# A two-layer feed-forward kernel: the second product with nine weight tiles a unit instead of ten, the low halves of the gate summed first

**Profile.** How to read it: one execution, slowest core, us unless ns; L and a number is a source line. 1 busy time by engine, 2 the same in 40 slices (tenths; PEclk the granted TensorE clock), 3 DMA queues, 4 the chain that set the end, 5 groups by cost and what they waited for, 6 DMA issues and landing times.

```text
span 1065.0 us, 22927 instructions
## 1 busy us (share of the span) xinstructions
PE 1060.6 (100%) x9728; PEld 1055.5 (99%) x9728; DVE 772.2 (73%) x932; ACT 638.6 (60%) x753; POOL 15.8 (1%) x23
## 2 busy tenths in 40 slices
PE   9999999999999999999999999999999999999998
PEld 8999999999999999999999999999999999999998
DVE  7866679888756637988876654898887664488777
ACT  8767765545566756454666566645465666564544
POOL 2300000000000000000000000000000000000000
PEclk9999999999999999999999999999999999999999
DMA  6510100001000000000110000000011000000000
GB/s 195 104 33 16 54 1 1 17 16 31 16 17 16 17 1 2 11 6 16 31 31 1 17 17 1 1 16 12 6 31 31 2 1 1 1 1 17 12 5 31
DMA packets 19571, 22.28 MB, mean 21 GB/s; under 512 B 3088, under 2 KB 14352, under 8 KB 19472
## 3 DMA queue, kind: packets, MB, share of 16 engines
q1 hardware_dynamic: 16992, 19.64, 6.4%
q0 software_dynamic: 2176, 0.79, 0.7%
q10 hardware_dynamic: 304, 0.40, 0.1%
HBM read 14.52 MB, written 6.29 MB: 20 GB/s over the span
## 4 chain that ended last, share of the span: by engine, by line
PE 100%; ACT 0%; issue 0%; DVE 0%
PE acc L871 51%; PE hid L851 47%; PE acc L1002 1%; PE acc L1009 0%; PE acc L980 0%; PE acc L851 0%; PE acc L968 0%; PE acc L971 0%; PE acc L970 0%; ACT stg L442 0%; DVE zero L545 0%
## 5 line engine op out<-in xcount | busy, mean ns | idle before, releaser
L851 PE MATMUL hid<-x,wi 64*128 64x512 f32 x4335 | 658.8, 376 | 0.0
L851 PEld LDWEIGHTS hid<-x,wi 64*128 64x128 f32 x4335 | 546.5, 186 | 0.8 <-ACT x L402 0.3
L871 PE MATMUL acc<-ghi,wo 64*128 64x512 f32 x3036 | 518.1, 376 | 0.0
L871 PE MATMUL acc<-glo,wo 64*128 64x512 f32 x2024 | 409.2, 376 | 0.0
L871 PEld LDWEIGHTS acc<-ghi,wo 64*128 64x128 f32 x3036 | 406.6, 186 | 0.5 <-issue 0.4
L664 DVE TENSOR_TENSOR glo<-g,ghi 128x1024 fp32r<-128x1024 f32 x214 | 261.3, 1221 | 188.9 <-ACT g L508 136.7
L508 ACT ACTIVATE g<-hid 128x1024 f32<-128x1024 f32 x213 | 217.4, 1020 | 163.8 <-PE hid L851 163.8
L871 PEld LDWEIGHTS acc<-glo,wo 64*128 64x128 f32 x2024 | 292.3, 186 | 0.5 <-DVE glo L653 0.4
L492 ACT ACTIVATE ghi<-hid 128x1024 fp32r<-128x1024 f32 x125 | 127.9, 1023 | 168.1 <-PE hid L851 167.8
L672 DVE SCALAR_TENSOR_TENSOR g<-hid,g 128x1024 f32<-128x1024 f32 x87 | 106.5, 1225 | 3.0
L670 DVE TENSOR_SCALAR g<-g 128x1024 f32<-128x1024 f32 x87 | 60.4, 694 | 60.6 <-ACT g L508 60.4
(11 more groups left out here) (90 smaller groups left out, 370.9 us busy)
## 6 DMA issues: line engine op xcount, KB each, us to landing
stg<-w_in SPq DMA_DIRECT2D x16, 256.0 KB, 3.4
outT<-stg SPq DMA_DIRECT2D x16, 256.0 KB, 2.0
xa<-x_rows SPq DMA_DIRECT2D x15, 259.0 KB, 3.0
stg<-w_out SPq DMA_DIRECT2D x16, 192.0 KB, 4.2
outT<-tail SPq DMA_DIRECT2D x16, 128.0 KB, 2.3
xb<-x_rows SPq DMA_DIRECT2D x30, 65.5 KB, 2.7
wo<-w_out POOLq DMA_DIRECT2D x4, 128.0 KB, 4.8
xa<-x_rows ACTq DMA_DIRECT2D x1, 259.0 KB, 2.7
```

Of the source, the lines that this page charges most:

```text
L851: return eng.matmul(hidden_part(u, t), wt, in_turn(mv), start=t == home and n == 0, stop=t == home and n == 4 if u < LAG else t != home an ...
L871: return eng.matmul(acc[s % 2][:, bank, :], wt[rows, 2 * j + t, cols], in_turn(mv), start=leads and j == 0 and n == 0, stop=not leads and ...
```

**Starting point.**

- time, median of 3: 1066.48 us (1066.27 to 1066.63)
- span of the profiled execution: 1065.0 us
- TensorE busy: 1060.6 us, 9728 matmuls
- VectorE busy: 772.2 us, 932 instructions
- ScalarE busy: 638.6 us, 753 instructions
- GpSimd busy: 15.8 us, 23 instructions
- granted clock of TensorE: 0.9 or more of full speed in every slice

**Reference program.**

```python
# x: (2, 4096, 192), weight: (8, 7), moe_w_in: (192, 2048), moe_w_out: (2048, 192), all float32
w = softmax(weight)                      # 8 heads, 7 taps
x = causal_7_tap_mix(x, w)               # each head's 24 channels with its own taps
h = x @ w_in;  x = (h * sigmoid(h)) @ w_out                               # first layer
h = x @ w_in2; out = where(h > 0, h, exp(min(h, 0)) - 1) @ w_out2         # second layer
```

**Modification.** The second product of a unit had ten tiles of 128 weight columns: for each of its two gate tiles, the high gate with 192 high and 192 low columns (six tiles in all), and the low gate with the high columns and, to fill the tile, the 64 low ones (four tiles). Now the output weights lie in 14 blocks of 64 columns, and a unit has nine tiles in three banks: six of the high gate, one of each low gate tile, and one of the sum of both, `gsum`. The sum meets high columns a of tile 0 and b of tile 1; what that has too much or too little is put right by difference blocks (the tile's own columns less those), which stand beside the high columns of 128 to 192 in the tiles of the single low gates. VectorE makes `gsum` (a 128x512 addition a unit, in the second layer in the period after the unit's own). A half matmul stream is 18 + 18 a unit, 18 slots with two abreast. The banks of a stage are three of a ring of four, and the parts are added up after the stage: ScalarE copies bank X into `main`, VectorE adds the upper half of it to bank Y as `tail`, ScalarE copies the lower half of Y into `main`, VectorE adds bank Z. The upper half of TensorE now runs seven slots ahead of the lower one. The second product comes three units behind up to unit 31 and four units behind from then on. One buffer of four chunks holds the inputs of both layers. All low weight parts of the first product are made on VectorE, those of the output weights on VectorE (256 columns) and GpSimd (four blocks, before made by accumulating DMAs for four pieces).

```diff
-    LAG = 3
     NG = 3
+    LEAD = 7
+    SHORT = 3
+    LONGER = GROUP * NPAIR
...
+    def second_of(u):
+        if u == LONGER:
+            return None
+        return u - SHORT if u < LONGER else u - SHORT - 1
     def evac_period(s, k):
-        return NPAIR * (s + 1) + LAG - 1 + (k if s < NSTAGE - 1 else 0)
-    LAST_PERIOD = evac_period(NSTAGE - 1, 0)
+        return NPAIR * (s + 1) - 1 + (SHORT - 1 if s < GROUP - 1 else SHORT) + k
+    LAST_PERIOD = NUNIT
...
+        wo = [sb(f"wo{l}", [P, NPAIR, NBLOCK * REST], F32R) for l in range(2)]
+        xs = sb("xs", [P, GROUP, 3, TOK], F32R)
+        xd = sb("xd", [P, GROUP // 2, TOK], F32R)
         ghi = sb("ghi", [P, NG, 2 * TOK], F32R)
         glo = sb("glo", [P, NG, 2 * TOK], F32R)
+        gsum = sb("gsum", [P, 2, TOK], F32R)
...
+        ring = ctx.enter_context(nc.psum_tensor("ring", [P, 4, TOK], F32))
...
+        def bank_x(s):
+            return ring[:, (0 - s) % 4, :]
+        def bank_y(s):
+            return ring[:, (1 - s) % 4, :]
+        def bank_z(s):
+            return ring[:, (2 - s) % 4, :]
...
+                    eng.wait_ge(s_woh, 2 * (q - NSTG + 1))
+                    eng.wait_ge(s_wol, q - NSTG + 1)
+                    eng.wait_ge(s_wod, 3 * (q - NSTG + 1))
+                w = out_rows(q)
+                eng.dma_start(stg_out(q, 0), w[:, 0, P:D]).then_inc(s_stgo[q % NSTG], 16)
+                eng.dma_start(stg_out(q, 1, 2), w[:, 0, 0:P]).then_inc(s_stgo[q % NSTG], 16)
+                eng.dma_start(stg_out(q, 3, 3), w[:, 1, :]).then_inc(s_stgo[q % NSTG], 16)
...
+            def differences(q):
+                eng.wait_ge(s_stgo[q % NSTG], 48 * (q // NSTG + 1))
+                eng.wait_ge(s_woh, 2 * (q + 1))
+                eng.tensor_tensor(wo_at(q, 13), stg_out(q, 3), wo_at(q, 10).bitcast(F32), ALU.subtract)\
+                   .then_inc(s_wod, 1)
+                eng.tensor_tensor(wo_at(q, 8), stg_out(q, 2), wo_at(q, 11).bitcast(F32), ALU.subtract)\
+                   .then_inc(s_wod, 1)
+                eng.tensor_tensor(two(wo_at(q, 3, 2), 1), two(stg_out(q, 2, 2), 1),
+                                  two(wo_at(q, 0, 8), 7).bitcast(F32), ALU.subtract).then_inc(s_wod, 1)
+            for q in range(3):
+                differences(q)
+            for u in range(NUNIT - 1):
...
+            def from_x(s):
+                eng.wait_ge(s_x, NPAIR * (s + 1))
                 if s:
-                    eng.wait_ge(s_tail, s)
-                eng.activation(swap[LOW, :], a[HIGH, 1, :], ACT.Copy).then_inc(s_swap, 1)
-                if layer(s) == 0:
-                    eng.activation(swap[HIGH, :], a[LOW, 1, :], ACT.Copy).then_inc(s_swap, 1)
+                    eng.wait_ge(s_first1, first_layer_before(s))
+                    eng.wait_ge(s_x2lo, 2 * first_layer_before(s))
+                if second_layer_before(s):
+                    eng.wait_ge(s_store, 32 * second_layer_before(s))
+                eng.activation(main[HIGH, :], bank_x(s)[LOW, :], ACT.Copy).then_inc(s_fromx, 1)
+                eng.activation(main[LOW, :], bank_x(s)[HIGH, :], ACT.Copy).then_inc(s_fromx, 1)
+            def from_y(s):
+                eng.wait_ge(s_tail, s + 1)
+                eng.activation(main[HIGH, :], bank_y(s)[LOW, :], ACT.Copy).then_inc(s_fromy, 1)
...
+            def silu_hi(u):
+                if u >= NG:
+                    eng.wait_ge(s_mm2, u - NG + 1)
+                eng.activation(ghi[:, u % NG, :], hidden(u), ACT.Silu).then_inc(s_ghi1, 1)
+            def take_x(u):
+                for s in range(NSTAGE - 1):
+                    if evac_period(s, 0) == u:
+                        from_x(s)
...
-                    if layer(u // NPAIR) == 0 and u >= 2:
-                        if u >= NG:
-                            eng.wait_ge(s_mm2, u - NG + 1)
-                        eng.activation(ghi[:, u % NG, :], hidden(u), ACT.Silu).then_inc(s_ghi1, 1)
+                    if layer(u // NPAIR) == 0 and 2 <= u < LONGER:
+                        silu_hi(u)
...
+                    if u >= LONGER:
+                        take_x(u)
                     if after_next(u):
                         gate_hi(u - 1)
+                    for s in range(NSTAGE - 1):
+                        if evac_period(s, 0) == u:
+                            from_y(s)
...
+            def gate_sum(u):
+                eng.wait_ge(s_glo, u + 1)
+                if u >= 2:
+                    eng.wait_ge(s_mm2, u - 1)
+                eng.tensor_tensor(gsum[:, u % 2, :], glo[:, u % NG, 0:TOK].bitcast(F32),
+                                  glo[:, u % NG, TOK:2 * TOK].bitcast(F32), ALU.add).then_inc(s_gsum, 1)
             def elu(u):
                 e = gate(u)
                 eng.wait_ge(s_fn, u + 1)
                 eng.tensor_scalar(e, e, 1.0, -1.0, ALU.min, ALU.add).then_inc(s_em1, 1)
+                take_tail(u)
                 eng.wait_ge(s_em1, urank(u))
...
+            def take_tail(u):
+                for s in range(NSTAGE - 1):
+                    if evac_period(s, 0) == u:
+                        sum_tail(s)
+            def sum_main(s):
+                eng.wait_ge(s_mm2, NPAIR * (s + 1))
+                eng.wait_ge(s_fromy, s + 1)
+                eng.wait_ge(s_fromx, 2 * s + 2)
+                eng.tensor_tensor(main[:, :], bank_z(s), main[:, :], ALU.add).then_inc(s_main, 1)
...
+                if 0 < u < NUNIT and not after_next(u) and (u < LONGER or layer(u // NPAIR)):
...
                             gate_low(u - 1)
+                            gate_sum(u - 1)
                     else:
-                        if u == hi_b_period(1, 0):
-                            conv_low_a(1)
-                            conv_low_b(1)
-                        if u:
+                        take_tail(u)
+                        if u == 0:
+                            first_gate()
+                        elif u < LONGER:
                             gate_low(u)
-                        else:
...
+                if LONGER <= u < NUNIT and layer(u // NPAIR) == 0:
+                    gate_sum(u - 1)
+                    gate_low(u)
+            sum_tail(NSTAGE - 1)
+            sum_main(NSTAGE - 1)
...
+            def x_free(s):
+                if s >= 2:
+                    eng.wait_ge(s_main, s - 1)
+                elif s == 1:
+                    eng.wait_ge(s_fn, 3)
+            def y_free(s):
+                if s:
+                    eng.wait_ge(s_fromx, 2 * s)
+            def z_free(s):
+                if s:
+                    eng.wait_ge(s_fromy, s)
+                else:
+                    eng.wait_ge(s_fn, 3)
...
+            def second(v, rows, bank, n, stop=False):
+                s, j = divmod(v, NPAIR)
...
+                to = [bank_x, bank_y, bank_z][bank](s)
...
+                k = [[9, 6, 12], [0, 11, 8], [2, 4, 10]][bank][n] * REST
+                if n < 2:
+                    mv = ghi[rows, v % NG, n * TOK:(n + 1) * TOK]
+                elif bank == 2:
+                    mv = gsum[rows, v % 2, :]
...
+                    t = 1 - bank
+                    mv = glo[rows, v % NG, t * TOK:(t + 1) * TOK]
+                return eng.matmul(to, wo[layer(s)][rows, j, k:k + P], in_turn(mv),
+                                  start=rows != LOW and j == 0 and n == 0, stop=stop)
...
+            def high_rows():
+                for u in range(SHORT, NUNIT + 1):
+                    v = second_of(u) if u < NUNIT else NUNIT - SHORT - 1
+                    if v is not None:
+                        s, j = divmod(v, NPAIR)
+                        gate_ready(v)
+                        for n in range(3):
+                            if n == 0 and j == 0:
+                                x_free(s)
+                            elif n == 0:
+                                eng.wait_ge(s_x, v)
+                            if n == 2:
+                                low_ready(v)
+                            last = second(v, HIGH, 0, n)
+                            if n == 2:
+                                last.then_inc(s_highx, 1)
+                            yield
+                        for n in range(3):
+                            if n == 0 and j == 0:
+                                y_free(s)
+                            elif n == 0:
+                                eng.wait_ge(s_y, v)
+                            last = second(v, HIGH, 1, n)
+                            if n == 2:
+                                last.then_inc(s_highy, 1)
+                            yield
+                        for n in range(3):
+                            if n == 0 and j == 0:
+                                z_free(s)
+                            elif n == 0:
+                                eng.wait_ge(s_mm2, v)
+                            if n == 2:
+                                eng.wait_ge(s_gsum, v + 1)
+                            last = second(v, HIGH, 2, n)
+                            if n == 2:
```

(227 more changed lines are left out.)

286 lines of the change are left out of this document (64 added, 222 removed).

**After the run.** New time over old: 1.0337, so slower.

| | before | after |
|---|---|---|
| time, median | 1066.38 us (1066.27 to 1066.63) | 1102.44 us (1101.58 to 1102.86) |
| ratio | | 1.0337, 95% interval 1.0322 to 1.0351 |

A forecast was written before the change was run, and what follows sets the result against it. TensorE was taken to bound the kernel, with VectorE setting the second layer's pace after the change: 1066.5 - 55.1 = 1011.4 us, plus 22.5 + 1 (second layer), 3 (loading) and 1 (evacuation), gave 1039 us, between 1021 and 1053.

The forecast's parts named there:

- First-layer groups have room: First-layer groups: VectorE has room for the added sums, so no loss was charged there.
- VectorE as the limit of the second layer: Second-layer groups: VectorE needs 132.7 us against TensorE's 124.0; three groups lose 7.5 us each, the last 1 us.
- the credit for buffers: Second-layer groups: the buffers of hidden tiles absorb about 1 us a group.
- The loading stretch: Weight loading, VectorE already busy: eight more sums, 5 us, and low parts made elsewhere before cost about 3 us.
- longer evacuation: End of the kernel: three banks are evacuated instead of two, plus 1 us.
- The rival that was named: Stage boundaries and second-layer units: bank chain holds TensorE 1 us at 31 boundaries, VectorE gaps 26 us; about 1096 us.
- the slot: TensorE: two half matmuls abreast take 0.2153 us; 19 slots a unit fall to 18, giving back 55.1 us over 256 units.

**Why the prediction was wrong.**

Forecast was 1039 us, 27 us faster; measured was 1102.4 us, 36 us slower. The forecast started from 1011.4 us, what is left if TensorE's 18 slots a unit are all that counts, and put 27.5 us on it. The runs put 91 us on it: 30.8 us for an input made a period later, 37.5 us for the sums, and 22.7 us that neither accounts for. So of the 63 us by which the forecast missed, 31 are the late input, 14 the sums and 19 the rest. (The kernels without the sums serve to tell the times apart; their output lacks a part of the low products.)

**The step that failed: the schedule that moved along with the arithmetic.** The prediction priced instructions and busy times, and gave no price at all to the lines of the diff that put the taps and the high and low parts of the next chunk's input one unit period later. The last low part now stands at the end of the last period before TensorE needs it. This is the largest single piece of the miss and, with the sums, the main cause of the kernel being slower. With the old periods put back and the sums kept, the kernel took 1071.6 us, 30.8 us less; TensorE's waits for that part, 25.8 us in 12 boundaries between first-layer stages, fell to 0.8 us. Some 18 of the 30.8 us were lost at the first three boundaries, where a unit took 10 to 11.5 us and not 3.9: there VectorE first serves a low gate and the weight pieces, TensorE stands up to 5.3 us, and then works at a granted clock of 0.50, 1.2 GHz, for 3.3 us or more. With the late period kept and only the low part put at its head there, the kernel took 1084.1 us, 18.4 us less: the place in VectorE's order is what costs there, and not its load. The other nine boundaries lost about 1.4 us each, 4.3 us a first-layer group (129.0 against 124.7 us).

**"First-layer groups have room" failed.** VectorE did have room, 98.5 us busy in a stretch of 129. But room over a stretch says nothing of a part that is due at one moment: these groups gained 0.0 us of the 6.9 that TensorE's fewer slots offered, 4.3 of them for the late input.

**VectorE as the limit of the second layer: right mechanism, term too small.** Forecast was 22.5 us for the first three second-layer groups and 1 us for the last. With the inputs early, leaving out the sums took the kernel from 1071.6 to 1034.1 us, 37.5 us: 9.5 to 9.8 us in each of three groups, 2.7 us in the last, 4.4 us in the first four stages. (With the inputs late, the same step was worth 33.3 us.) The work was priced well: 132.7 us a group were forecast, and VectorE was busy 133.5 us of 136 in such a stretch of the kernel after, with no wait that the profile lists. What was too generous was the credit for buffers: 1 us a group was to be absorbed, and instead the group took 2.5 us and more beyond VectorE's work. That the work comes in bunches fits the unit times, but no run tried it: units in which VectorE also has taps or adds up banks mostly took 4.2 to 5.3 us, the others about 3.88, TensorE's own 18 slots, so TensorE can't win back in light units what it lost in heavy ones.

**The loading stretch, 3 us forecast, was far off.** The first four stages took 28.8 us more than before, not 4 us less. 18 us of that is the late input and 4.4 us the sums. With both out they still took 131.3 us, 6.8 us more than before, against 6.7 us less that the slots of these 31 units offered; these 13.5 us are most of the 22.7 that neither cause accounts for. The profile of that kernel shows waits of TensorE there: 2.7 us once for the bank that unit 2's hidden tile still held, 1.5 us for the low part of the next input's first 128 channels, and 1.1 us in two waits for a weight's low part. After the first two the granted clock falls to 0.50 for 2 us or more. The 1.5 us may be of the same kind as the main cause: the kernel before made this low part at the head of its period, and the kernel after and every variant of it made it at the end. No run moved it, nor was any other change behind these waits tried. The rest of the 22.7 us lies in the three later first-layer groups, 2.2 us each, and in the last group, 2.9 us, for which 1 us of longer evacuation was forecast; its cause stays open too.

**The rival that was named was the wrong one.** A chain of copies and sums that frees the banks was to hold TensorE 1 us at each of 31 boundaries, and gaps in VectorE's order were to cost 0.2 us a second-layer unit, 26 us; together they gave 1096 us. The waits for the copy that frees the third bank came to 7.1 us in 9 boundaries, and to 0.3 us with early inputs and no sums. Of the second half at most a good third came: the first three second-layer groups took 1.7 to 2.6 us more than forecast (before less 6.9 us of slots, plus 7.5 us), up to 0.08 us a unit. That the total came out near 1096 us is luck, since the late input isn't in it.

**What held:** the slot. 1160 half matmuls in 125.8 busy us of a second-layer stretch, in the kernel with early inputs and no sums, are 0.217 us a slot. The Trainium skill, page "TensorE: Matmul & The Clock Gate", section "Wait — 56ns, not 53.3ns?", gives 215.7 ns for back-to-back matmuls of 512 columns at 2.4 GHz, which agrees with 1226 in 132 us before, 215.3 ns.

So both causes had to be there for a loss of this size: with either one taken away the kernel stood within 0.5% of the one before (1071.6 us with early inputs, 1069.2 us without the sums), and without both it was 3.0% faster (1034.1 us). No kernel that computes the whole output with nine tiles a unit was faster than the one before: the best of them here is the one with early inputs.

**What to carry to other kernels.**

When a diff changes the work and the schedule together, price the two apart: for each producer that moved, compare the moment at which its last output is ready with the moment at which the bottleneck engine first reads it, with all that stands ahead of it in its own queue. Busy time with room in it doesn't protect such a hand-over; one boundary wait of 4.8 us here cost 6.6 us, since the clock fell as well. And where a second engine comes near the limit of the first, give no credit for buffers without a row that shows it: 1 us a group was credited here, and the second-layer groups took 2.5 us and more beyond VectorE's busy time. Counting its work unit by unit, and not as an average of the stage, would have shown the heavy units; that their bunching is what cost the time was not tried.

**What the runs showed of the hardware.**

The half clock can follow a single wait: in the kernel after, TensorE stood for 4.78 us up to 93.16 us, with the granted clock at 0.99 while it stood, and then ran at a granted clock of 0.50 for 3.3 us, the two costs being 4.78 and some 1.6 us (an estimate, half of its busy time in this stretch).

VectorE's 128x512 sum took 676 ns at best, 692 ns as a median and 833 ns at worst, the kernel after:

```profile
L687 DVE TENSOR_TENSOR gsum<-glo x255: 676/692/833, 18.3 to 1091.1; 128x512 fp32r<-128x512 f32 x128
```

A 128x1024 subtraction of VectorE that takes 1.22 us elsewhere took 1.34 us at 35.14 us, while GpSimd made weight differences:

```profile
35.14 1.34 DVE L680 TENSOR_TENSOR glo<-g,ghi 128x1024 fp32r<-128x1024 f32 x1
```

```profile
35.35 1.44 POOL L379 TENSOR_TENSOR wo<-stg,wo 128x128 fp32r<-128x128 f32 x1
```

GpSimd's own 128x128 difference took 1.44 us there and 0.63 us at 53.4 us, where it overlapped only shorter operations of VectorE. Overlap doesn't always cost: of 13 such subtractions that overlapped a weight difference of GpSimd, four took 1.33 to 1.47 us and nine 1.22 to 1.24 us; none of the other 241 took more than 1.25 us. The Trainium skill, page "SBUF — State Buffer", section "SBUF: two separate sides", says that a VectorE operation with two SBUF inputs and a GpSimd operation that reads SBUF exclude each other from a shared pair of ports; the four long ones fit that, the nine others don't show it, and no run here separated the two engines.
